# Linear attention on one core: one tile at a time, or pairs of tiles

## The diff under test

The attention goes by pairs of tiles `(c, 0), (c, 1)` and `(c, 2), (c, 3)`. TensorE makes each kind of product for both tiles before the next kind, in another order of kinds: the scores of the next pair, what the states give, both updates, masked scores with values, the bonus of the pair after the next, the bonus rows, the turns. VectorE's two state steps and `kst` are one instruction for both tiles, and its state steps stand one pair later. `am` has four buffers, two of them in parts of `xT_h` and `xT_l` that the attention does not use. `y`, `upd`, `turned_ps` and `bonus_ps` hold two tiles side by side in the same banks. ScalarE's copies of the bonus take two tiles at once. GpSimd's `rk` waits in addition until the scores of two tiles before have begun to be done. The turned keys and rows are loaded four tiles ahead, not two.

```diff
-        am = sb("am", [P, 2, 2, 4 * P])
+        am_sb = sb("am", [P, 2, 2, 4 * P])
+        am = [am_sb[:, i, :, :] for i in range(2)] + [x[:, :, :] for x in am_more]
...
-        turned_ps = bank7[:, 0:P]
-        bonus_ps = bank7[:, P:2 * P]
+        turned_ps = bank7[:, 0:2 * P].rearrange("p (i t) -> p i t", i=2)
+        bonus_ps = bank7[:, 2 * P:4 * P].rearrange("p (i t) -> p i t", i=2)
...
-                        if b + 2 < B:
-                            load_turned(c, b + 2)
-                        elif not last:
-                            load_turned(c + 1, b + 2 - B)
+                        if not last:
+                            load_turned(c + 1, b)
 
                 load_turned(0, 0)
                 load_rows(0, 0)
                 load_turned(0, 1)
+                load_rows(0, 1)
+                load_turned(0, 2)
+                load_turned(0, 3)
...
                         pool.wait_ge(loadedT[b], turned_in(c, b))
                         wait(pool, bonus_done, n - 1)
+                        if n >= 2:
+                            pool.wait_ge(scored, 2 * (n - 2) + 1)
...
+                    for b0 in (0, 2):
+                        n0 = B * c + b0
+                        past = [(c, 0), (c, 1)] if b0 else [] if is_first(c) else [(c - 1, 2), (c - 1, 3)]
+                        for c_past, b_past in past:
+                            take(c_past, b_past)
+                        act.wait_ge(bonus_turned, n0 + 2)
+                        wait(act, bv_made, n0)
+                        act.activation(bonus[:, :, :, :].rearrange("p i q r -> p (i q) r"),
+                                       bank7[:, 0:2 * P].rearrange("p (g r) -> p g r", r=EP)[:, :, 0:2],
+                                       ACT.Copy).then_inc(bonus_taken, 2)
+                        if not (last and b0):
+                            keep_bonus(n0 + 2)
+                        for b in (b0, b0 + 1):
+                            act.wait_ge(loaded[b], 16 * (c + 1))
+                            act.wait_ge(bonus_taken, n0 + 2)
+                            wait(act, summed, n0)
+                            if is_first(c) and b == 0:
+                                act.wait_ge(tables_made, 5)
...
+                def advance(c, b):
+                    n = B * c + b
+                    dve.wait_ge(updated, n + 2)
+                    wait(dve, state_new, n)
+                    dve.tensor_tensor(state_sum[0:ROWS, :, :, :], state[0:ROWS, b:b + 2, :, :], by_pair(upd),
+                                      ALU.add).then_inc(state_added, 2)
+                    dve.wait_ge(state_added, n + 2)
+                    dve.wait_ge(state_read, n + 2)
+                    dve.tensor_tensor(state[0:ROWS, b:b + 2, :, :], state_sum[0:ROWS, :, :, :], wide(wlast),
+                                      ALU.mult).then_inc(state_new, 2)
+
...
+                    for b0 in (0, 2):
+                        for b in (b0, b0 + 1):
+                            n = B * c + b
+                            wait(dve, summed, n - B + 1)
+                            for s in range(2):
+                                dve.wait_ge(scored, 2 * n + s + 1)
+                                dve.tensor_tensor(am[b][:, s, :], scores[b % 2][s][:, :], mask[:, :],
+                                                  ALU.mult).then_inc(masked, 1)
+                        if is_first(c) and b0 == 0:
                             scale_t(0, 0)
-                            scale(0, 1)
-                        if b + 2 < B:
-                            scale(c, b + 2)
-                        elif not last:
-                            scale(c + 1, b + 2 - B)
-                        if not last:
-                            if b + 1 < B:
-                                scale_t(c, b + 1)
-                            else:
-                                scale_t(c + 1, 0)
-
-                        if is_first(c) and b == B - 1:
+                        for b in (b0, b0 + 1):
+                            if b0 == 0:
+                                scale(c, b + 2)
+                            elif not last:
+                                scale(c + 1, b - 2)
+                        if b0:
+                            if not last:
+                                advance(c, 0)
+                        elif not is_first(c):
+                            advance(c - 1, 2)
+                        if not last and not (is_first(c) and b0 == 0):
+                            scale_t(c, b0)
...
-                    wait(pe, bonus_kept, n)
+                    wait(pe, bonus_kept, n - b % 2)
+                    if is_first(c) and b == 2:
+                        pe.wait_ge(bonus_taken, 2)
+                    at = (2 + b % 2) * P
                     for q in range(PAIRS):
-                        last = pe.matmul(bank7[q * EP:(q + 1) * EP, P:2 * P], u_sb[0:ROWS, q, :], rk[0:ROWS, b % 2, q, :],
+                        last = pe.matmul(bank7[q * EP:(q + 1) * EP, at:at + P], u_sb[0:ROWS, q, :], rk[0:ROWS, b % 2, q, :],
                                          start=True, stop=True, skip_group_check=True)
                     last.then_inc(bonus_done, 1)
 
                 def turn_bonus(c, b):
                     n = B * c + b
-                    pe.wait_ge(bonus_kept, n + 1)
+                    pe.wait_ge(bonus_kept, n + 2)
                     wait(pe, bonus_taken, n)
-                    pe.transpose(turned_ps, bonusT[:, :], ident[:, :]).then_inc(bonus_turned, 1)
+                    for i in range(2):
+                        pe.transpose(turned_ps[:, i, :], bonusT[:, i, :], ident[:, :]).then_inc(bonus_turned, 1)
...
+                def score_pair(c, b):
+                    for t in (b, b + 1):
+                        score(c, t)
+
+                def from_state(c, b):
                     n = B * c + b
...
+                    wait_apart(pe, passed_pe, (y_taken, n), (state_new, n - B + 2))
+                    for t in (b, b + 1):
                         for q in range(PAIRS):
                             for half in range(2):
                                 r = row_of(q, half)
                                 rows = slice(r * HI, r * HI + D)
...
+                                last = pe.matmul(out_rows(t, q, slice(half * HI, half * HI + D)),
+                                                 state[rows, t, q, :], rs[rows, t, q, :],
+                                                 start=(t == b and q < 2), stop=False, skip_group_check=True)
                         last.then_inc(state_read, 1)
 
...
+                def updates(c, b):
+                    n = B * c + b
+                    wait_apart(pe, passed_pe, (scaled_t, n + 2), (state_added, n))
+                    for t in (b, b + 1):
                         for q in range(PAIRS):
                             for r in range(2):
...
+                                at = (t - b) * PAIRS * D + q * D
+                                last = pe.matmul(upd[r * HI:r * HI + D, at:at + D], kst[:, t, head_at(q, r)],
+                                                 v_sb[:, t, head_at(q, r)], start=(t == b and q == 0), stop=True,
                                                  skip_group_check=True)
                         last.then_inc(updated, 1)
...
+
+                def from_scores(c, b, final):
+                    for t in (b, b + 1):
+                        if final:
+                            pe.wait_ge(loaded[t], 16 * (c + 1))
+                        pe.wait_ge(masked, 2 * (B * c + t) + 2)
+                        if is_first(c):
+                            wait(pe, y_taken, b)
+                        for q in range(PAIRS):
+                            for half in range(2):
+                                r = row_of(q, half)
+                                pe.matmul(out_rows(t, q, slice(half * HI, half * HI + D)), v_sb[:, t, head_at(q, r)],
+                                          am[t][:, r, q * P:(q + 1) * P],
+                                          start=(is_first(c) and t == b and q < 2), stop=False,
+                                          skip_group_check=True)
+
+                def bonus_rows(c, b):
+                    for t in (b, b + 1):
+                        pe.wait_ge(bv_made, B * c + t + 1)
+                        for q in range(PAIRS):
+                            last = pe.matmul(out_rows(t, q, slice(0, ROWS)), bv[:, t % 2, q, 0:ROWS], ident[:, :],
+                                             start=False, stop=True, is_transpose=True, skip_group_check=True)
+                        last.then_inc(summed, 1)
+
+                def chunk(c, last):
+                    for b in (0, 2):
+                        begins, ends = is_first(c) and b == 0, last and b == 2
+                        after = (c, 2) if b == 0 else (c + 1, 0)
+                        if not begins and not ends:
+                            score_pair(*after)
+                        if is_first(c):
```

(192 more changed lines are left out.)

## The computation

```python
state = np.zeros((B, H, D, D))                       # 4, 8, 48, 48
for t in range(S):                                   # 768 tokens
    kt, vt, rt = k[:, :, t], v[:, :, t], r[:, :, t]
    cur = np.einsum('bhd,bhe->bhde', u[None] * kt, vt)
    y[:, :, t] = np.einsum('bhd,bhde->bhe', rt, state + cur)
    state = w[None, :, :, None] * state + np.einsum('bhd,bhe->bhde', kt, vt)
...
x = h_in - np.tanh(h_in)                             # h_in = y @ w_in, then x @ w_out
...                                                  # then one expert of 8 for each token
```

## The kernel as it stood

| | before |
|---|---|
| median of three runs | 833.66 us |
| the profiled execution's own time | 831.45 us |
| its span in the trace | 829.7 us |
| attention's tile products (first to last product into `y`) | 21.5 to 109.8 us |
| TensorE (PE) busy in the span | 813.6 us (98%) |
| VectorE (DVE) busy | 641.5 us (77%) |
| ScalarE (ACT) busy | 510.9 us (62%) |
| GpSimd (POOL) busy | 218.8 us (26%) |
| granted TensorE clock, mean | 0.991 of full speed |

### Its profile

One profiled execution on the slowest core, in us unless ns is written; L12 is line 12 of the kernel. 1 busy time (PEld: TensorE's weight loads), 2 busy tenths in 40 slices (PEclk: granted clock), 3 DMA queues, 4 the chain that ended last, 5 costly groups with the idle time before them and its releaser, 6 DMA issues. The chain is left out here.

```text
span 829.7 us, 18089 instructions
## 1 busy us (share of the span) xinstructions
PE 813.6 (98%) x5820; PEld 740.3 (89%) x5821; DVE 641.5 (77%) x984; ACT 510.9 (62%) x1067; POOL 218.8 (26%) x239
## 2 busy tenths in 40 slices
PE   8999989999999999999999999999999999999996
PEld 7777768889999999999999999899999999999995
DVE  8999959999998998998999998845445464637552
ACT  5766777767767666666666866635455463646553
POOL 6425524321111111111111332123223222232211
PEclk9999999999999999999999999989999999999998
DMA  8989943225234224333422667479896769693540
GB/s 231 261 277 297 324 125 93 70 62 190 90 110 156 101 88 135 130 101 114 147 94 90 227 203 259 158 252 390 307 336 234 264 225 389 242 364 119 184 164 9
DMA packets 86141, 157.89 MB, mean 190 GB/s; under 512 B 8027, under 2 KB 23533, under 8 KB 86096
## 3 DMA queue, kind: packets, MB, share of 16 engines
q1 hardware_dynamic: 58384, 100.82, 37.1%
q10 hardware_dynamic: 23744, 45.69, 15.4%
q0 software_dynamic: 3968, 10.82, 3.7%
HBM read 117.97 MB, written 40.70 MB: 191 GB/s over the span
## 5 line engine op out<-in xcount | busy, mean ns | idle before, releaser
L1332 POOL TENSOR_TENSOR ew_l<-ew_raw,ew_h 128x512 fp32r<-128x512 f32 x48 | 62.3, 1299 | 272.3 <-DVE poly L1559 268.0
L1252 PE MATMUL y_ps<-wout_h,g_h 128*128 128x392 f32 (+1 forms) x388 | 131.8, 340 | 0.4 <-DVE g_l L1550 0.4
L1254 PE MATMUL y_ps<-wout_h,g_l 128*128 128x392 f32 (+1 forms) x388 | 131.4, 339 | 0.0
L1253 PE MATMUL y_ps<-wout_l,g_h 128*128 128x392 f32 (+1 forms) x388 | 131.4, 339 | 0.0
L1252 PE MATMUL h_ps<-xT_h,win 128*128 (+1 forms) x288 | 113.4, 394 | 1.3 <-DVE diff L1540 0.9
L1254 PE MATMUL h_ps<-xT_h,win 128*128 (+1 forms) x288 | 113.3, 393 | 0.0
L1253 PE MATMUL h_ps<-xT_l,win 128*128 (+1 forms) x288 | 112.8, 392 | 0.0
L1739 DVE SCALAR_TENSOR_TENSOR ex_hT_l<-e_bank,ex_hT_h 128x512 fp32r<-128x512 f32 x48 | 33.2, 691 | 102.7 <-ACT ex_hT_h L2022 102.7
L1559 DVE COPY_PREDICATED poly<-large,diff 128x512 f32<-128x512 uint8 x96 | 72.0, 750 | 17.5 <-DVE poly L1555 17.5
L1440 ACT ACTIVATE g_h<-poly 128x512 fp32r<-128x512 f32 x96 | 61.5, 640 | 30.9 <-DVE poly L1559 30.8
L1924 PE MATMUL e_bank<-ex_xT_l,w_ex 128*128 128x256 f32 x285 | 80.4, 282 | 0.0
(11 more groups left out here) (255 smaller groups left out, 1989.1 us busy)
## 6 DMA issues: line engine op xcount, KB each, us to landing
w_raw<-in_w ACTq DMA_DIRECT2D x26, 1536.0 KB, 11.5
ew_raw<-in_w SPq DMA_DIRECT2D x48, 256.0 KB, 2.7
w_h<-ew_h SPq DMA_DIRECT2D x48, 256.0 KB, 2.3
w_l<-ew_l SPq DMA_DIRECT2D x48, 256.0 KB, 2.0
w_ex<-w_h SPq DMA_DIRECT2D x8, 1536.0 KB, 7.8
w_ex<-w_l SPq DMA_DIRECT2D x8, 1536.0 KB, 13.2
kv_sb<-in_kv SPq DMA_DIRECT2D x24, 384.0 KB, 6.0
krT_sb<-in_krT SPq DMA_DIRECT2D x44, 192.0 KB, 5.9
```

The costliest lines, as they stand in the source:

```text
L1252: pe.matmul(out, lh, rh, start=start, stop=False, skip_group_check=apart)
L1253: pe.matmul(out, lh, rl, start=False, stop=False, skip_group_check=apart)
L1254: return pe.matmul(out, ll, rh, start=False, stop=stop, skip_group_check=apart)
L1332: pool.tensor_tensor(ew_l[:, slot, :], raw, ew_h[:, slot, :].bitcast(F32), ALU.subtract).then_inc(ew_l_made, 1)
```

## Expected

TensorE was taken to bound the attention; saving 0.3 to 0.37 us a tile over some 22 tiles (6.6 to 8 us), less about 2 us for filling and draining, left 5 to 6: 828.2 us, 822.5 to 833.0 at 8 in 10.

## On the chip

Change in run time: +2.6%.

The change made the kernel slower: 855.18 us (median of four runs, 851.83 to 856.89) against 833.83 us in the same comparison, a ratio of 1.0255 (95% interval 1.0233 to 1.0278). I had forecast 828.2 us.

The account below looks back on a forecast made before the run.

Parts of the forecast that it names:

- TensorE's gaps between kinds of product: Attention, TensorE: weight load's issue waits, 11.0 us or 0.73 us a tile; pairs were to save about 0.37.
- The sum: Attention: 0.3 to 0.37 us a tile over some 22 tiles, 6.6 to 8 us, less about 2, leaving 5 to 6.
- half a tile for filling: Both ends of the attention: pairs fill and drain more slowly, put at half a tile, about 2 us.
- VectorE would follow: Attention: VectorE, 4% behind TensorE, was expected to lose some 0.3 to 0.4 us a tile too.
- `rk` beside the masking: Attention: the new wait on the scores moves GpSimd's product beside the masking, away from VectorE's large product.
- the large product: VectorE's product in the attention: 1.21 us alone, 2.04 us while GpSimd's product runs.
- shorten by 0.3 us before they are full: Attention, DMA engines as next limit: at share 0.93, a tile can shorten by about 0.3 us.

Follow-up runs that it names:

- the five edited ones: Changed kernel with low part later, 841.67 us; third tile's rk without key-scaling wait, 854.39; both, 837.97; rk without scores wait, 857.28; both plus late w_out loads, 840.45.
- both edits: Changed kernel with GpSimd's low part behind the fourth tile's rk and the third tile's rk not waiting for the first key scaling: 837.97 us.

## Review

### Why the prediction was wrong

The prediction said 828.2 us, because pairs halve TensorE's gaps between kinds of product; the kernel took 855.18 us. The main cause is an order on an engine that was not the bottleneck. GpSimd makes `rk` for each tile and, in the last three chunks, the low part of a piece of `w_in` (a feed-forward weight, split into a high part and the remainder) between the second and the third tile's `rk`. That low part needs the high part, which ScalarE makes only after the values `bv` of the preceding chunk's fourth tile. With that one statement moved behind the fourth tile's `rk`, the kernel took 841.67 us, 13.5 us less; beside the kernel before of the same comparison (832.8 us) 8.9 us of the loss are left, of 21.

- **The step that failed.** The sum had the gaps between TensorE's products and half a tile for filling, and checked that VectorE would follow. For GpSimd's side it put nothing: it moved the product `rk` beside the masking and took it, without a reason, that `rk` would be there in time. It did not follow GpSimd's program in order. Before, GpSimd's wait of 5.9 us for the high part (the low part then ran at 60.0 us) cost nothing, since TensorE wanted the third tile's `rk` only at 64.97 us: it waited 0.2 us for `rk` in all. By pairs, the same `rk` is wanted by the bonus products of the very pair whose `bv` precedes the high part. In the changed kernel's trace TensorE waits 13.3 us for `rk` at three places. The other candidate, the new wait of `rk` for the scores, is not the cause: without it the kernel took 857.28 us.
- **The clock added to it.** After the first of these gaps (5.2 us of waiting) the granted clock stood at 0.50 and a pair without any wait took 13.09 us, not 7.42: 5.7 us more, on top of the gap. With the low part moved the clock stayed at 1.00 from 30 to 104 us. So the denser products were not what lowered it. The Trainium skill's page "TensorE: Matmul & The Clock Gate" (Part 1) says that the throttled level is the default and activity releases it; the fall after the idle stretches agrees. Activity alone did not bring the clock back at once: TensorE was busy for nearly all of 72 to 84 us at 0.50.
- **The start was mis-sized.** I put 2 us on filling; the bonus rows of the first pair came 9.9 us late (28.78 against 18.91). It is the same kind of wait: TensorE waited 6.1 us for `rk` ahead of them, and the granted clock was 0.66 from 16 to 26 us (1.00 in the kernel before). One part is that the third tile's `rk` waits for the first key scaling, which now covers two tiles and two loads, while the first state updates stand behind that tile's bonus: without that wait the waits for `rk` shrink to 1.6 us, the first updates start 4.0 us earlier and the first pair's rows 3.65. Alone that gave 854.39 us, no resolvable gain; on top of the moved low part it gave 837.97 against 841.67 us. The rest of the start, 6.2 us of lateness, was not taken apart.
- **The gain was real, and larger than forecast, where nothing starved it.** I forecast 0.3 to 0.37 us a tile; two tiles took 7.42 instead of 8.48 us, 0.53 a tile. The forecast counted 11.0 us of the weight load's gaps in 62 us, in which it was idle for 14.5 (62.00 less 47.52): it left the shorter ones out, and they shrink too. In the two stretches of five pairs shown in the last section its idle time falls from 9.8 to 4.3 us, 0.55 a tile, which accounts for the gain. Also right: `rk` beside the masking leaves the large product at 1.18 us, not 2.04.
- **The DMA engines did become the limit.** I let a tile shorten by 0.3 us before they are full and still took up to 0.37. With the low part moved and the start's wait off, five pairs from 59 to 102 us took 8.54 us each, as long as before (8.48), at a DMA share of 1.04; with 3 MB of w_out loads issued behind the attention's own, so out of that stretch, they took 7.42. Yet the total was then 840.45 us, since the next products that need w_out waited 8.4 us for those loads.

What remains open: how the 5.2 us over the kernel before, with both edits, divide between the start and the DMA engines. In that kernel's trace the first pair comes 7.8 us late and the tenth still 7.8, so the pairs hardly win back what the start loses. In the changed kernel and in four of the five edited ones the third pair takes 8.9 to 10.5 us, where later ones take 7.4: in the changed kernel's trace TensorE waits there 0.38 us for scaled keys and rows and 0.71 for the key scaling, both VectorE's work; in three of the edited ones a gap of 0.6 to 1.25 us with no releaser in the trace is added, whose cause is not known.

### What to carry to other kernels

When the order of products on the bound engine changes, walk through the program of every engine that feeds it, statement by statement, and ask at which product each result is now wanted; an idle wait on a slack engine (here 5.9 us that cost nothing) is slack used up by the new order, and work parked there blocks what stands behind it. A gap on TensorE is to be priced with the stretch at the lower clock that follows it. Before counting a gain per tile, hold it against the room that the transfers leave.

### What was not expected of the hardware

- The lower clock outlasted the gap by far: granted 0.50 (1.2 GHz) from 72 to 84 us, with TensorE busy for 1.87 to 2.00 of every 2 us in it. The gap itself was two waits, 3.64 and 1.54 us, with 0.43 us of work between them.
- TensorE's busy time did not show its headroom. It was busy for 100% of both stretches below (columns: stretch, length, PE, PEld, DVE, ACT, POOL, clock, DMA share, GB/s). The first is five pairs of the kernel before, 8.48 us each:

```profile
51.70:94.00 42.30, 42.30 (x772) 32.52 (x770) 41.22 (x62) 29.63 (x113) 18.96 (x12) 1.00 0.95 303
```

The second is five pairs of the one with both edits and late w_out loads, 7.42 us each:

```profile
57.60:94.70 37.10, 37.10 (x775) 32.82 (x771) 34.46 (x45) 26.73 (x103) 17.54 (x13) 1.00 0.96 281
```

The weight load's share rose from 77% (32.52 of 42.30) to 88% (32.82 of 37.10). The Trainium skill's page "Perfetto Trace Analysis" (Identifying the Most-Contended Engine) says that the busy time of matmuls is a poor measure of headroom and that of the weight loads a better one; these two rows agree.
